# Setup in the order of need, the output gate as exponentials and a logarithm tile by tile, and first gathers of the last stage released block by block

## What was changed

Setup: the two gate rows are loaded on two queues; only tiles 0 and 1 are loaded before `m` is written to DRAM. Tile 2's decay arguments are now spread by TensorE as well (`EARLY = 3`), and the broadcast that opens each spread is in bfloat16. The spreads of tiles 1 and 2 are put between the matmuls of tile 0. The output gates are loaded for each tile, and `exp_gate` replaces the sigmoid by exp, log and exp of 128x320 for each tile. Three instead of four experts' w2 are loaded during the attention, and one of the w1 loads moves. The w1 of blocks 2 to 5 are queued ahead of `w_out` and `w_in`. The 12 last blocks of `y_dram` are first filled with zeros. The gathers of the last stage's tiles 0 and 1 wait for a count of stored blocks that routing computes, and their rows are weighed and added by VectorE alone; the matmuls that kept TensorE busy ahead of the last stage are gone.

```diff
-EARLY = 2
+EARLY = 3
@@ SyncE
-            for u in range(U):
-                sp.wait_ge(zeroed, u + 1)
-                load(u, u)
+            for t in range(2):
+                sp.wait_ge(zeroed, t + 1)
+                load(t, t)
+                load_og(t, t)
             sp.wait_ge(m_ready, 1)
             sp.dma_start(m_dram, m_row[:]).then_inc(m_out, 16)
+            sp.wait_ge(zeroed, U)
+            load(2, 2)
             sp.wait_ge(m_out, 16)
-            for t in range(EARLY, U):
-                load_mb(t, t)
+            load_mb(EARLY, EARLY)
+            load(3, 3)
+            for t in range(2, U):
+                load_og(t, t)
             for t in range(U, NT):
                 sp.wait_ge(pv_done, t - U + 1)
                 load(t, t % U)
                 load_mb(t, t % U)
                 store(t - U, t % U)
-                if t == U:
+                load_og(t, t % U)
+                if t == U + 1:
                     fold(w1_now[:, 0], w1[0], w1_in[0])
-                elif t % 2:
-                    load_w2((t - U) // 2)
+                elif t in (6, 8, 10):
+                    load_w2(t // 2 - 3)
...
-            for ex in range(U, E):
+            for ex in range(3, E):
                 load_w2(ex)
             sp.wait_ge(table_ready, 2)
             load_w1(1, 1)
+            for b in range(2, 6):
+                sp.wait_ge(b_hidden, 2 * (b - 1) + R)
+                load_w1(b, b % 2)
...
+            sp.dma_start(y_dram[(NBLK - BLANK) * P:NBLK * P].rearrange("(b p) n -> p b n", p=P),
+                         x2[:].unsqueeze(1).broadcast_to([P, BLANK, DM])).then_inc(y_blank, 16)
@@ GpSimd
-            for u in range(2):
-                pool.wait_ge(y_out[u], 16 * ((NBLK + 1 - u) // 2) + 16)
-            pool.wait_ge(b_hidden, 2 * NBLK + R)
...
-            gather_y(0)
-            gather_y(1)
+            pool.wait_ge(table_ready, 3)
+            for t in range(B):
+                stored = pool.value_load(y_needed[0:1, t:t + 1], min_val=3, max_val=NBLK + 2)
+                pool.wait_ge(y_kept, stored)
+                pool.sem_inc(y_go, 1)
+                pool.wait_ge(y_go, t + 1)
+                gather_y(t)
+            pool.wait_ge(y_kept, NBLK + 2)
             gather_y(2)
@@ ScalarE
-            act.wait_ge(og_in[0], 16)
-            act.activation(gate_o[:, 0:U], gate_o[:, 0:U], ACT.Sigmoid).then_inc(sigmoids, 1)
-            act.preload_act_table_set("natural_log_exp_and_others")
...
+            def exp_gate(t):
+
+                act.wait_ge(og_in[t % U], 16 * (t // U + 1))
+                act.activation(gate_o[:, t % U], gate_o[:, t % U], ACT.Exp, scale=-1.0).then_inc(gate_step, 1)
+                act.wait_ge(gate_step, 2 * t + 1)
+                act.activation(gate_o[:, t % U], gate_o[:, t % U], ACT.Ln, bias=1.0).then_inc(gate_step, 1)
+                act.wait_ge(gate_step, 2 * t + 2)
+                act.activation(gate_o[:, t % U], gate_o[:, t % U], ACT.Exp, scale=-1.0).then_inc(gate_e, 1)
...
             for t in range(1, NT):
                 copy_xT(t - 1)
                 if t + 2 < NT:
                     grow(t + 2)
-                if t == 2:
-                    act.wait_ge(og_in[1], 16)
-                    act.activation(gate_o[:, U:NT], gate_o[:, U:NT], ACT.Sigmoid).then_inc(sigmoids, 1)
-                    act.preload_act_table_set("natural_log_exp_and_others")
+                if t + 1 < NT:
+                    exp_gate(t + 1)
@@ VectorE
-            combine(0, 0)
-            copy_xT(0, s_turned, s_xT)
+            def combine_alone(t, u):
+
+                dve.wait_ge(s_gathered[u], 32)
+                step(dve.tensor_scalar(yab[:, u, 0], yab[:, u, 0], top_w[:, 0, t:t + 1], None, ALU.mult))
+                dve.wait_ge(s_turned, done(t - 1))
+                dve.scalar_tensor_tensor(out=x2[:], in0=yab[:, u, 1], scalar=top_w[:, 1, t:t + 1],
+                                         in1=yab[:, u, 0], op0=ALU.mult, op1=ALU.add).then_inc(s_x2, 1)
@@ TensorE
-            pe.wait_ge(over_ready, 2)
-            spread_m(0)
+            pe.wait_ge(over_ready, 4)
+            block_future(0)
...
-            spread_m(1)
+            spread_m(0, loc_row)
...
                 if t == 0:
...
+                    pe.wait_ge(m_ready, 1)
+                    block_future(1)
+                    spread_m(1, loc_row)
...
+                values(t, u)
+                if t == 0:
+                    pe.wait_ge(decay_ready, 1)
+                    block_future(2)
+                    spread_m(2, m_row)
...
             pe.wait_ge(win_in, 48)
-            keep_warm(36)
             turn_tile(0)
```

More of the change, by code:

```diff
@@ L46 @@
 NN = 2 * NT
-EARLY = 2
+BLANK = 12
+EARLY = 3
 NEG = -1.0e30
@@ L89, in build @@
         block_expert = place("block_expert", [P, NBLK], I32)
+        y_needed = place("y_needed", [P, B], I32)
         stats = place("stats", [P, 16])
@@ L118, in build @@
         eb = place("eb", [P, NBLK])
+        need_f = place("need_f", [P, B])
         stage = cursor[0]
@@ L138, in build @@
         x_sb = place("x_sb", [P, U, DM])
-        gate_o = place("gate_o", [P, NT, DM])
+        gate_o = place("gate_o", [P, U, DM])
         decay = place("decay", [P, 2, H, P])
@@ L162, in build @@
         start_c = place("start_c", [P, 1])
-        over = place("over", [P, P])
+        over = place("over", [P, P], BF16)
+        ident16 = place("ident16", [P, P], BF16)
         f_row = place("f_row", [ROWS, P])
@@ L194, in build @@
         ps_inter = ps_b[:, 0]
+        spread_banks = ((ps_b[:, 0], ps_l), (ps_t[:], ps_r), (ps_b[:, 0], ps_l))
         ps_state = ps_b[0:KP, 1, 0:H * DV]
@@ L199, in build @@
         gates_in = sem("gates_in")
-        og_in = [sem(f"og_in{k}") for k in range(2)]
-        sigmoids = sem("sigmoids")
+        og_in = [sem(f"og_in{u}") for u in range(U)]
+        gate_step = sem("gate_step")
+        gate_e = sem("gate_e")
         small_in = sem("small_in")
@@ L208, in build @@
         turned_copied = sem("turned_copied")
-        loc_copied = sem("loc_copied")
         ends_spread = sem("ends_spread")
@@ L256, in build @@
         y_out = [sem(f"y_out{u}") for u in range(2)]
-        y_all_out = sem("y_all_out")
+        y_kept = sem("y_kept")
+        y_go = sem("y_go")
+        blank_set = sem("blank_set")
+        y_blank = sem("y_blank")
         win_in = sem("win_in")
@@ L290, in _ @@
                 sp.sem_inc(s, 16)
-            for k, row in enumerate((f_row, i_row)):
-                sp.dma_start(row[:], gates[k].rearrange("r (c s) -> c r s", c=NCH)).then_inc(gates_in, 16)
+            sp.dma_start(f_row[:], gates[0].rearrange("r (c s) -> c r s", c=NCH)).then_inc(gates_in, 16)
             def load(t, u):
@@ L299, in load, with load_og @@
                 sp.dma_start(kvo_sb[:, u], kvo[t]).then_inc(qkv_in[u], 16)
+            def load_og(t, u):
+                sp.dma_start(gate_o[:, u], og[:, t]).then_inc(og_in[u], 16)
             def load_mb(t, u):
@@ L350, in _ @@
             sp.dma_start(wout_sb[:], w_out.rearrange("(k p) n -> p k n", p=P)).then_inc(wout_in, 16)
+            sp.wait_ge(blank_set, 1)
+            sp.dma_start(y_dram[(NBLK - BLANK) * P:NBLK * P].rearrange("(b p) n -> p b n", p=P),
+                         x2[:].unsqueeze(1).broadcast_to([P, BLANK, DM])).then_inc(y_blank, 16)
             fold(win_sb, w_in, win_in)
-            with sp.Fori(0, (NBLK - 3) // 2) as i:
+            with sp.Fori(0, (NBLK - 7) // 2) as i:
                 for u in range(2):
-                    sp.wait_ge(b_hidden, 2 * (i * 2 + 1 + u) + R)
-                    load_w1(i * 2 + 2 + u, u)
+                    sp.wait_ge(b_hidden, 2 * (i * 2 + 5 + u) + R)
+                    load_w1(i * 2 + 6 + u, u)
             sp.wait_ge(b_hidden, 2 * (NBLK - 2) + R)
@@ L389, in _ @@
             pool.memset(over[:], 0.0).then_inc(over_ready, 1)
-            pool.wait_ge(over_ready, 1)
+            pool.memset(ident16[:], 1.0).then_inc(over_ready, 1)
+            pool.wait_ge(over_ready, 2)
             pool.affine_select(out=over[:], in_=over[:], pattern=[[1, P]], compare_op=ALU.is_ge,
                                fill=BLOCKED, base=0, channel_multiplier=-1).then_inc(over_ready, 1)
+            pool.affine_select(out=ident16[:], in_=ident16[:], pattern=[[-1, P]], compare_op=ALU.is_equal,
+                               fill=0.0, base=0, channel_multiplier=1).then_inc(over_ready, 1)
             def weigh_keys(t):
@@ L420, in open_gate @@
                 pool.wait_ge(tden_ready, t + 1)
-                pool.wait_ge(sigmoids, 1 if t < U else 2)
+                pool.wait_ge(gate_e, t + 1)
                 if t >= U:
@@ L424, in open_gate @@
                     pool.wait_ge(x_turned, t - U + 1)
-                pool.tensor_tensor(x_sb[:, t % U], tden[:, t % 2].rearrange("p h d -> p (h d)"), gate_o[:, t],
+                pool.tensor_tensor(x_sb[:, t % U], tden[:, t % 2].rearrange("p h d -> p (h d)"), gate_o[:, t % U],
```

(102 more changed lines are left out.)

## The program it belongs to

```python
# 1. attention: batch 2, heads 8, sequence 768, head size 40 (loop over t)
m_new = maximum(f_gate[t] + m, i_gate[t])
f_stab, i_stab = exp(f_gate[t] + m - m_new), exp(i_gate[t] - m_new)
C = f_stab * C + i_stab * outer(v[t], k[t]);  n = f_stab * n + i_stab * k[t]
y[t] = 1 / (1 + exp(-o_gate[t])) * (C @ q[t]) / maximum(abs(n @ q[t]), 1)
# 2. experts: x is 1536 x 320, w1 8 x 320 x 1024, w2 8 x 1024 x 320
noisy = x @ w_gate + log1p(exp(x @ w_noise)) * noise       # top 2 of 8 are kept
out[mask] += top2_w * (maximum(x[mask] @ w1[e], 0) @ w2[e])
# 3. dense: w_in 320 x 1024, w_out 1024 x 320
h = x @ w_in;  solu = h * softmax(h)
result = ((solu - mean) / sqrt(var + 1e-6) * g_ln) @ w_out
```

## Baseline

| | |
|---|---|
| time, median of 3 runs | 559.73 us (558.65 to 564.19) |
| profiled execution | 557.41 us, span 555.2 us |
| TensorE matmuls busy | 526.4 us (95%) |
| VectorE / ScalarE / GpSimd busy | 31% / 24% / 18% |
| decay L535, ScalarE, 128x128, x80 | 24.5 us, mean 389 ns |
| w_sb (one expert's w2), issue to landing | 1280 KB, 10.2 us |
| mb_sb from m_dram, issue to landing | 512 KB, 7.3 us |

### Its profile

The page is one execution under the profiler, slowest core; times in us unless marked ns, Lnnn a source line. Parts: engine busy times, 40 slices in busy tenths (PEclk is TensorE's granted clock), DMA queues, the critical chain, the costliest instruction groups (busy, mean ns, idle before and its releaser), DMA issues.

```text
span 555.2 us, 10118 instructions
## 1 busy us (share of the span) xinstructions
PE 526.4 (95%) x3581; PEld 414.3 (75%) x3582; DVE 174.8 (31%) x454; ACT 134.2 (24%) x285; POOL 101.4 (18%) x132
## 2 busy tenths in 40 slices
PE   8488998989999999999999999999998999999996
PEld 7487997977888888878787878888876465655654
DVE  3434666720101010101001010101003767666753
ACT  4156542001111121212111111112111223333232
POOL 2165671020101010100101010100005113213000
PEclk9877999999999999999999999999999999999999
DMA  7699891999454646364545545464202111111000
GB/s 202 216 321 341 264 328 50 334 309 287 160 194 136 218 125 226 121 221 133 205 149 183 172 160 194 136 218 124 114 23 79 43 36 47 59 40 53 25 25 24
DMA packets 40352, 87.39 MB, mean 157 GB/s; under 512 B 4748, under 2 KB 21292, under 8 KB 40204
## 3 DMA queue, kind: packets, MB, share of 16 engines
q1 hardware_dynamic: 32284, 70.99, 39.0%
q0 software_dynamic: 2640, 9.01, 5.1%
q10 hardware_dynamic: 5408, 7.12, 4.1%
HBM read 78.05 MB, written 9.06 MB: 157 GB/s over the span
## 4 chain that ended last, share of the span: by engine, by line
PE 84%; DMA 5%; DVE 4%; issue 3%; ACT 2%; POOL 1%; SPq 0%; POOLq 0%; DVEq 0%; ACTq 0%
PE ps_y L1131 23%; PE ps_a L1118 20%; PE ps_y L1175 9%; PE ps_a L1114 6%; PE ps_a L1166 4%; PE ps_lr L1166 3%; PE ps_y L1036 3%; PE ps_t L1095 2%; PE ps_a L991 2%; PE ps_b L1184 2%; DMA w_now<-w 2%; PE ps_b L1001 2%; PE ps_lr L1045 1%; PE ps_a L1163 1%; DMA m_dram<-m_row 1%
## 5 line engine op out<-in xcount | busy, mean ns | idle before, releaser
L1131 PE MATMUL ps_y<-w_sb,hiddenT 128*128 x496 | 138.7, 433 | 0.6 <-ACT y_sb L586 0.6
L1118 PE MATMUL ps_a<-xT,w_now 128*128 128x128 f32 x992 | 119.0, 278 | 0.0
L1131 PEld LDWEIGHTS ps_y<-w_sb,hiddenT 128*128 128x128 f32 x496 | 91.8, 190 | 35.5 <-issue 1.1
L1118 PEld LDWEIGHTS ps_a<-xT,w_now 128*128 128x128 f32 x992 | 113.1, 192 | 3.8
L844 DVE COPY xT<-ps_t 64x128 f32<-64x128 f32 x86 | 24.3, 282 | 255.5 <-PE ps_t L1095 254.9
L469 POOL DMA_INDIRECT xg<-x_dram,token_idx x31 | 29.6, 954 | 257.2 <-PE ps_t L1095 236.8
L578 ACT ACTIVATE hiddenT<-ps_a 128x512 f32<-128x512 f32 x62 | 37.0, 598 | 133.5 <-PE ps_a L1118 133.5
L1175 PE MATMUL ps_y<-wout_sb,hT 128*128 128x320 f32 x192 | 53.9, 434 | 1.9 <-DVE hT L901 1.9
L1175 PEld LDWEIGHTS ps_y<-wout_sb,hT 128*128 128x128 f32 x192 | 35.6, 190 | 16.1 <-DVE hT L901 2.4
L586 ACT COPY y_sb<-ps_y 128x320 f32<-128x320 f32 x31 | 13.2, 426 | 126.8 <-PE ps_y L1131 126.8
L1114 PEld LDWEIGHTS ps_a<-xT,w_now 64*128 64x128 f32 x496 | 30.1, 187 | 16.8 <-issue 15.3
(11 more groups left out here) (191 smaller groups left out, 465.9 us busy)
## 6 DMA issues: line engine op xcount, KB each, us to landing
w_now<-w SPq DMA_DIRECT2D x31, 1024.0 KB, 4.9
w_sb<-w SPq DMA_DIRECT2D x8, 1280.0 KB, 10.2
w_now<-w SPq DMA_DIRECT2D x62, 128.0 KB, 5.4
mb_sb<-m_dram SPq DMA_DIRECT2D x10, 512.0 KB, 7.3
y_dram<-y_sb ACTq DMA_DIRECT2D x31, 160.0 KB, 2.3
kvo_sb<-kvo SPq DMA_DIRECT2D x12, 324.0 KB
qk_sb<-qk SPq DMA_DIRECT2D x24, 160.0 KB
x_dram<-x_sb SPq DMA_DIRECT2D x12, 160.0 KB, 4.4
```

The costliest lines, as they stand in the source:

```text
L1118: last = pe.matmul(ps_a[:, f // 4, (f % 4) * P:(f % 4 + 1) * P], w1_now[:, u, k * F + f * P:k * F + (f + 1) * P], xT[:, k], start=False, s ...
L1131: last = pe.matmul(ps_y[:, 0:DM], hiddenT[:, u, k], w.rearrange("p o n -> p (o n)"), start=(k == 0), stop=(k == FT - 1))
```

## On the chip

The edit saved 1.1% of the run time.

The changed kernel takes 550.47 us in the median (548.45 to 555.46, four runs) beside 559.19 us for the kernel before in the same comparison: a ratio of 0.9889, with a 95% interval of 0.9848 to 0.9931. One execution of the kernel before, at 564.19 us, fell in a slower state, and the ratio leaves it out: it gives 1.1%, or some 6 us, where the two medians lie 1.6%, or 8.7 us, apart. Either way the kernel is faster, clear of the noise, and not by the 4% of the forecast. The profiled execution took 548.46 us with a span of 546.4 us, against 555.2 us.

What follows compares the result with a forecast made beforehand. TensorE was taken to bound the kernel, with gains only from its stops and low clock: 12.5 (attention) + 8.6 (last stage) + 1 (w1) = 22, from 559.7 to 537.5 us, range 531 to 545 us.

Steps and rivals of the forecast that it cites:

- 12.5 us from the attention: Attention: about 10.7 us from the start and 5.3 us from the sigmoid's stop, with 3.5 us taken back for DMA.
- 8.6 from the last stage: Last block's copy to first dense matmul: with tiles 0 and 1 gathered earlier it starts near 416.3, not 424.91 us.
- 1 from w1: Expert weight loads: the w1 queued ahead of w_out saves 1 us more.
- 3.5 us for it: Attention: 3.5 us taken back from the gain, as full DMA engines must bring the same tiles sooner.
- the last tile near 75 us, about when it is needed: Attention's loads: some 18.8 MB from 15 us on, at about 315 GB/s, bring the last tile near 75 us.
- the DMA engines' share of 0.96: Attention, 60 to 80 us: DMA engines already at 0.96 before the change; 3.5 us taken back.
- The start: Attention's start: GpSimd's wait goes; scores of tile 2 start near 24 us instead of 34.68, about 10.7 us saved.
- The gate: ScalarE in the attention: new gate costs about 1.5 us per tile, 4.5 of 5.55 us in all, and fits.
- the 5.3 us of the sigmoid's stop: Attention, tiles 3 to 5: steps of 8.1 and 8.3 us instead of 5.55 counted as a 5.3 us gain.
- The forecast's own way to a slower kernel: Attention: exp/log table reloads, ScalarE 7.1 us a tile, attention 12 us longer, late early gathers: 567 us; over 1% slower 0.02.

## Review

### Why the prediction was wrong

The forecast was 537.5 us (531 to 545): 12.5 us from the attention, 8.6 from the last stage, 1 from w1. The measured time is 550.47 us, outside the range: a gain of 8.7 us between the medians. The traces of one execution each, 8.8 us apart, divide the missing 13 us: the attention gained 6.5 instead of 12.5 us, the stretch from its end to the last expert block lost 4.8 us instead of gaining 1, the last stage gained 8.9 instead of 8.6, and 1.8 us at the very end are a low clock of that one execution of the changed kernel.

**The main cause.** The attention's data and 5.2 MB of expert weights have to pass the DMA engines in the same stretch. The kernel before came to tile 2 at 34.7 us with some 8.3 MB moved, and the sigmoid of eight tiles gave the DMA engines another pause. The changed kernel was there at 23.1 us with some 4.7 MB moved, and TensorE then stood still in its turn, for the broadcasts of m (the running maxima, 512 KB for each tile). In it the nine steps from tile 2 to tile 11 took 59.7 us, against 54.7 us before. With every weight load taken out of the attention (and the w2 of three experts not loaded at all) they took 49.5 us, and the whole kernel took 543.02 us. So the loads cost 10.2 us; in two other executions with the same loads the steps took 57.6 and 62.8 us, which makes it 8 to 13. The forecast had 3.5 us for it. This is the term that was mis-sized, and with 6.7 us it is the largest single part of the miss. It is about half of it: even without those loads the kernel did not come down to 537.5 us.

**Why the term came out too small.** The step that failed is "the last tile near 75 us, about when it is needed". The average behind it was good: 18.8 MB at 315 GB/s were forecast, 311 GB/s were measured from 15 to 76.5 us, and the last broadcast landed at 76.5 us. The date at which it is needed was wrong. GpSimd masks tile t + 2 before it opens the output gate of tile t, which TensorE needs next. In the run without the weights the gate of tile 9 opened at 68.8 us, so the broadcast for tile 11, with 1.1 us for its mask, was due by about 67.7 us; that is an estimate from this run, and 8.8 us earlier than it came. Each tile in the middle has such a date too. With w1 and the first w2 issued 5.6 us apart, at 26 and 31.6 us, the broadcast issued at 29.75 us took 11.9 us to land. GpSimd waited for it with the gate of a finished tile behind it, TensorE waited 2.2 us for that gate, and the step took 9.5 us instead of 5.55. Over the nine steps TensorE stood still for 6.2 us; the other 4.0 of the 10.2 us are the low clock behind the stops (16 matmuls of the values took 3.00 us there and 1.95 us otherwise). The forecast quoted the DMA engines' share of 0.96 before the change, and used it for the mean rate alone.

**The start: right.** With tile 2's decay arguments taken from TensorE, forecast were the scores of tile 2 near 24 us instead of 34.68; they came at 23.1 us. The wait of GpSimd for the DRAM round trip in front of the first gate is gone. The round trip itself is shorter as well: the write of m took 6.21 us to land in the kernel before, where a load of 1280 KB had gone out 1.8 us ahead of it on another queue, and 1.6 us in the changed kernel.

**The gate: the cost was right, the worth was not.** Three passes of 0.45 to 0.47 us fit beside the other work of ScalarE, without a table load. With two of the passes left out the scores of tile 11 came no earlier (86.8 us instead of 82.8), and in the changed kernel TensorE waited 0.8 us in all for what stands behind them, so the gate holds little. But the 5.3 us of the sigmoid's stop were counted as a gain. In the kernel before with the new gate the nine steps took 55.6 us beside 54.7: the stop turned into waits for DMA. That is one execution, and the edit also moved the load of the later output gates and let tile 2 start 4.2 us earlier, so it does not show what the gate alone is worth.

**Behind the attention: forecast as a gain of 1 us, and 4.8 us lost.** This is the second half of the miss, and a term that the forecast put at nothing. Five instead of four w2 loads are left for then. Block 0's gather, issued at 104.93 us, 4.0 us behind the last of them, took 6.7 us to land. With four loads it took 3.9 us in the kernel before, 7.2 us behind the last of them, and 4.0 us in that kernel with the new gate; with five and no other weights in the attention 6.8 us. That it competes with these loads is argued from this and not shown by a run of its own. TensorE waits 2.9 us for it, and the granted clock is 0.83 in 110 to 120 us, which makes block 0's first layer 1.6 us longer (6.5 instead of 4.9 us). The w1 queued ahead of w_out won 1.2 us at block 2, and the next one, for block 6, now issued behind w_out, the zeros and w_in, was 1.4 us late. The forecast had seen the first of the two.

**The last stage: right.** With tiles 0 and 1 gathered early the first dense matmul was forecast 8.6 us sooner after the last block. Between the last block's second layer and the first dense matmul the traces differ by 8.9 us. With the two gathers put back behind the last store the gap was 10.03 us instead of 1.29, and the time rose from 0.9889 to 1.0011 of the kernel before, so this one piece, 6.8 to 8.7 us by the way it is counted, is about as large as the whole measured gain.

**The rivals.** The forecast's own way to a slower kernel, table loads at every change between exp and log, did not happen. (Its price was not added up right either: 12 us on 559.7 give 571.7 and not 567.) That the tile loads suffer from standing behind w2 in one queue fell too: with the three w2 loads on ScalarE's queue SyncE issued without a stop, and one broadcast took 15.76 us to land and the scores of tile 11 came at 84.0 us, in one execution. The weights are also not w2 alone: with all w2 after the attention, and w1 left in it, one broadcast still took 14.29 us and the nine steps 55.7 us; the total stayed at 0.9887, since block 1 then waited for its weights.

What stays open: where the 5.3 us come from by which the scores of tile 11 moved between executions (81.53 to 86.80 us, in kernels that load the same bytes in the same order); whether an order of the weight loads exists that costs neither the attention nor the blocks; and what it would win to let GpSimd open the gate of a tile before it masks the tile two ahead, so that a late broadcast holds nothing that is ready. None of this was tried.

### What to carry to other kernels

A stop of the bounding engine is only worth its length if nothing else used it. Before a removed wait is counted as a gain, look at the DMA share in the stretch behind it. It was 0.96 here, and the transfers set the next date. Each transfer on the way then has to be checked against the instruction that waits for it first, and not the last one against the mean rate. That instruction can stand two tiles ahead, in the queue of another engine, with work in line behind it that is ready to go. A gather that runs at the end of a long stage can be released by a count of the pieces that it needs; here that turned 10 us from the last copy to the first dense matmul into 1.3.

### What the runs showed of the hardware that was not expected

- A transfer on another queue did not make room. With the w2 loads moved to ScalarE's queue, SyncE's two issues of q and k fell from 5.70 us to 0.70 us together, and the same tile's broadcast behind them landed in 15.76 instead of 10.17 us. In the changed kernel each long issue of the attention stood right behind a 1280 KB load in the same queue.
- GpSimd's memset of 128x7680 float32 ran from 74.66 to 81.16 us, and a VectorE tensor_scalar on 128x8 elements that started at 77.67 us ended at 81.18 us: 3.51 us where it takes 0.17 us. The Trainium skill, in "SBUF — State Buffer", section "SBUF: two separate sides", describes a port pair that VectorE and GpSimd share and lock for a whole instruction; this trace agrees, as the small operation ended 0.02 us after the memset.
- A write of 48 KB to DRAM took 6.21 us from issue to landing in the kernel before, where ScalarE had issued a load of 1280 KB 1.8 us earlier and the DMA engines were busy 0.96 to 1.01 in 16 to 20 us. It took 1.52 us where that load came 2.6 us behind it and the engines were at 0.11 to 0.17. That the small transfer waited for the large one on another queue is read from these two traces and was not tested by itself. It stands in the chain ahead of tile 2 and accounts for all of that run's earlier start.
